# Attention scores from unsplit q and k, query tiles by turns in the two row halves of TensorE

**Trace summary.** The page is one execution under the profiler, slowest core; times in us unless marked ns, Lnnn a source line. Parts: engine busy times, 40 slices in busy tenths (PEclk is TensorE's granted clock), DMA queues, the critical chain, the costliest instruction groups (busy, mean ns, idle before and its releaser), DMA issues.

```text
span 921.7 us, 14295 instructions
## 1 busy us (share of the span) xinstructions
PE 894.9 (97%) x5032; PEld 802.1 (87%) x5032; DVE 521.8 (57%) x1285; ACT 370.1 (40%) x998; POOL 178.4 (19%) x187
## 2 busy tenths in 40 slices
PE   6788999999999999999999999999999999999998
PEld 4667989889899898989989889899898898998996
DVE  5987787786543454743626827636368267264331
ACT  5666655555242233613506416224165153251320
POOL 4665733332031400000005220000033200000000
PEclk9878999999999999999999999999999999999999
DMA  6466545451131124132124342321242333303102
GB/s 189 154 196 214 163 133 186 128 180 51 57 109 58 53 82 140 46 115 92 58 82 136 92 152 78 115 92 45 82 137 90 115 128 94 113 1 114 58 30 74
DMA packets 58326, 97.46 MB, mean 106 GB/s; under 512 B 8816, under 2 KB 29456, under 8 KB 58256
## 3 DMA queue, kind: packets, MB, share of 16 engines
q1 hardware_dynamic: 54224, 80.03, 27.2%
q10 hardware_dynamic: 4032, 16.52, 5.7%
HBM read 72.85 MB, written 23.67 MB: 105 GB/s over the span
## 4 chain that ended last, share of the span: by engine, by line
PE 83%; DVE 5%; DMA 5%; POOL 3%; issue 2%; ACT 1%; SPq 1%; DVEq 0%; POOLq 0%
PE bank L1146 31%; PE bank L1128 19%; PE bank L1081 11%; PE bank L1090 11%; PE bank L1063 4%; PE bank L1031 3%; PE bank L1048 3%; DMA stage<-w 3%; POOL wc_lo L569 2%; DMA acc_dram<-acc 1%; PE bank L1071 1%; DVE probs L860 1%; DVE sums_eps L874 1%; ACT w_hi L600 0%; DVE acc L813 0%
## 5 line engine op out<-in xcount | busy, mean ns | idle before, releaser
L1128 PE MATMUL bank<-xc_hi,wc_hi 128*128 128x384 f32 x504 | 170.2, 338 | 2.6 <-ACT snap L633 2.4
L1128 PE MATMUL bank<-xc_hi,wc_lo 128*128 128x384 f32 x504 | 169.3, 336 | 0.0
L1146 PE MATMUL bank<-w_hi,hs_hi 128*128 128x512 f32 x432 | 168.3, 390 | 1.0 <-DVE hs_lo L805 1.0
L1128 PE MATMUL bank<-xc_lo,wc_hi 128*128 128x384 f32 x504 | 169.2, 336 | 0.0
L1146 PE MATMUL bank<-w_hi,hs_lo 128*128 128x512 f32 x432 | 168.4, 390 | 0.0
L1146 PE MATMUL bank<-w_lo,hs_hi 128*128 128x512 f32 x432 | 168.3, 390 | 0.0
L633 ACT ACTIVATE snap<-bank 128x384 f32<-128x384 f32 x108 | 52.9, 489 | 229.3 <-PE bank L1128 229.1
L813 DVE SCALAR_TENSOR_TENSOR acc<-bank,share,acc 128x512 f32<-128x512 f32 x54 | 40.4, 748 | 138.8 <-PE bank L1146 138.8
L569 POOL TENSOR_TENSOR wc_lo<-stage,wc_hi 128x256 fp32r<-128x256 f32 x36 | 28.2, 810 | 433.4 <-DVE w_sums L762 433.4
L1128 PEld LDWEIGHTS bank<-xc_hi,wc_hi 128*128 128x128 f32 x504 | 95.1, 189 | 6.0 <-ACT snap L633 3.9
L805 DVE SCALAR_TENSOR_TENSOR hs_lo<-snap,hs_hi 128x384 fp32r<-128x384 f32 x108 | 63.5, 588 | 60.4 <-ACT hs_hi L643 58.8
(11 more groups left out here) (87 smaller groups left out, 1485.2 us busy)
## 6 DMA issues: line engine op xcount, KB each, us to landing
stage<-w SPq DMA_DIRECT2D x128, 128.0 KB, 2.7
qk_raw<-qk ACTq DMA_DIRECT2D x28, 576.0 KB, 4.2
acc_dram<-acc SPq DMA_DIRECT2D x54, 256.0 KB, 2.0
acc<-acc_dram SPq DMA_DIRECT2D x54, 256.0 KB, 2.9
xs<-x_dram SPq DMA_DIRECT2D x16, 768.0 KB, 5.2
inv_bc<-inv_dram SPq DMA_DIRECT2D x32, 144.0 KB, 3.0
x_dram<-x SPq DMA_DIRECT2D x4, 1152.0 KB, 6.1
out<-acc SPq DMA_DIRECT2D x18, 256.0 KB, 2.0
```

Of the source, the lines that this page charges most:

```text
L1128: last = pe.matmul(ps[:, 0:GROUP], wt[:, w], xt[:, at], start=first and k == 0 and m == 0, stop=k == HALF_K - 1 and m == 2, skip_group_che ...
L1146: last = pe.matmul(y_later[t % 2][:, :], ht[:, h], wt[:, f * DM:(f + 1) * DM], start=at == 0 and m == 0, stop=at == FT - 1 and m == 2)
```

**Starting point.**

| | us |
|---|---|
| median of three runs | 917.22 |
| lowest, highest | 914.86, 917.44 |
| the profiled execution: time, span | 923.48, 921.7 |
| busy in it: TensorE | 894.9 (97%) |
| VectorE | 521.8 (57%) |
| ScalarE | 370.1 (40%) |
| GpSimd | 178.4 (19%) |

**Task.**

```python
scores = scale * np.matmul(q, k.transpose(0, 1, 3, 2))          # 32 heads, 576 x 576, depth 64
mask = (rel >= 0) & (rel < 128)
scores = np.where(mask, scores + bias[None], -1e9)
scores = scores - np.max(scores, axis=-1, keepdims=True)
attn = np.exp(scores)
attn = attn / (np.sum(attn, axis=-1, keepdims=True) + 1e-09)
x = np.matmul(attn, v)                                          # then to 2304 x 512
...
for e in range(4):                                              # w1[e]: 512 x 1024, w2[e]: 1024 x 512
    h = np.maximum(x @ w1[e], 0.0)
    out += p[:, e:e + 1] * (h @ w2[e])
```

**Patch.** The scores of all heads are made from unsplit float32 q and k of depth 64. Both are loaded twice, to rows 0 to 63 and 64 to 127 of a buffer, as heads from 2 on had them before; tiles 0, 2 and 4 use the lower numbered 64 rows of the array and tiles 1 and 3 the others, in the order 0, 1, 2, 3, 4, and the two groups write to different PSUM banks. The split of q and k, with its buffers, goes from ScalarE, VectorE and GpSimd. TensorE multiplies zeros eight times before the first scores. There are four q/k buffers in place of three, all loaded whole and first; v comes in one padded transfer in place of two; two other loads and the shares move a little in order; `w_sums` gets memory of its own.

```diff
-SLOTS = [(0, 1), (2, 3), (4,)]
+SLOTS = [(0, 2), (1, 3), (4,)]
+BANK_OF = {u: b for b, units in enumerate(SLOTS) for u in units}
...
-RAW = 2
-QKBUFS = 3
+QKBUFS = 4
+IDLE = 8
...
         def load_qk(eng, n):
-            back = n - QKBUFS
-            if back >= RAW:
-                eng.wait_ge(q_lo_done, back + 1 - RAW)
-                eng.wait_ge(k_lo_done, back + 1 - RAW)
-            else:
-                need(eng, scores_ready[2], back + 1)
-            rows = DH if n < RAW else P
-            eng.dma_start(qk_raw[n % QKBUFS][0:rows, :], qk[n:n + 1, 0:rows, :].rearrange("a d s -> (a d) s"))\
+            need(eng, scores_ready[2], n - QKBUFS + 1)
+            eng.dma_start(qk_raw[n % QKBUFS][:, :], qk[n:n + 1, :, :].rearrange("a d s -> (a d) s"))\
                .then_inc(qk_in[n % QKBUFS], 16)
...
             for n in range(QKBUFS):
                 load_qk(sp, n)
-            sp.wait_ge(v_zeroed, VBUFS)
+            sp.dma_start(share[:, :], dp).then_inc(dp_in, 16)
             load_v(0)
+            load_v(1)
             for c in range(STAGES):
                 load_chunk(c)
-            load_qk(sp, QKBUFS)
-            load_v(1)
-            sp.dma_start(share[:, :], dp).then_inc(dp_in, 16)
...
-            def q_low(n):          # GpSimd
-                pool.tensor_tensor(lower, qk_raw[n % QKBUFS][DH:P, 0:SEQ], lower.bitcast(F32),
-                                   ALU.subtract).then_inc(q_lo_done, 1)
-            def k_low(n):          # GpSimd
-                pool.tensor_tensor(k_lo[n % 2][:, :], qk_raw[n % QKBUFS][:, SEQ:2 * SEQ],
-                                   k_hi[n % 2][:, :].bitcast(F32), ALU.subtract).then_inc(k_lo_done, 1)
-            def make_q_hi(n):      # ScalarE
-                act.activation(q_stack[n % 2][:, :], qk_raw[n % QKBUFS][:, 0:SEQ], ACT.Copy).then_inc(q_hi_done, 1)
-            def make_k_hi(n):      # VectorE
-                dve.tensor_copy(k_hi[n % 2][:, :], qk_raw[n % QKBUFS][:, SEQ:2 * SEQ]).then_inc(k_hi_done, 1)
...
+            dve.memset(pt[:, 0:P], 0.0).then_inc(idle_set, 1)
...
-            def scores(n, b):
-                par = n % 2
-                if n < RAW:
-                    pe.wait_ge(qk_in[n % QKBUFS], (n // QKBUFS + 1) * 16)
-                else:
-                    pe.wait_ge(q_lo_done, n + 1 - RAW)
-                    pe.wait_ge(k_lo_done, n + 1 - RAW)
-                need(pe, scores_read[b], n)
-                for i, u in enumerate(SLOTS[b]):
-                    ...
-                    for m, keys_half in enumerate((k_hi, k_lo)):
-                        last = pe.matmul(out_s, q_stack[par][:, q0:q0 + ROWS[u]],
-                                         keys_half[par][:, k0:k0 + keys], start=m == 0, stop=m == 1)
-                last.then_inc(scores_ready[b], 1)
+            def scores(n, banks):
+                raw = qk_raw[n % QKBUFS]
+                pe.wait_ge(qk_in[n % QKBUFS], (n // QKBUFS + 1) * 16)
+                for b in banks:
+                    need(pe, scores_read[b], n)
+                for u in sorted(chain(*(SLOTS[b] for b in banks))):
+                    b = BANK_OF[u]
+                    at, half = SLOTS[b].index(u) * SPAN, slice(b % 2 * DH, (b % 2 + 1) * DH)
+                    q0, k0, keys = u * P, max(u - 1, 0) * P, COL1[u] - COL0[u]
+                    last = pe.matmul(s_bank(n, b)[0:ROWS[u], at:at + keys], raw[half, q0:q0 + ROWS[u]],
+                                     raw[half, SEQ + k0:SEQ + k0 + keys], start=True, stop=True)
+                    if u == SLOTS[b][-1]:
+                        last.then_inc(scores_ready[b], 1)
...
-            for b in range(3):
-                scores(0, b)
+            pe.wait_ge(idle_set, 1)
+            for i in range(IDLE):
+                pe.matmul(bank[5][:, 0:P], pt[:, 0:P], pt[:, 0:P], start=True, stop=True)
+            scores(0, (0, 1, 2))
+            pe.wait_ge(ident_made, 2)
+            pe.wait_ge(pt_pad_set, 1)
             for j in range(STEPS):
                 if live(j + 1):
-                    scores(j + 1, 0)
-                    scores(j + 1, 1)
-                    if j + 1 <= S2_ALONE:
-                        scores(j + 1, 2)
+                    scores(j + 1, (0, 1, 2) if j + 1 <= S2_ALONE else (0, 1))
...
                 if live(j + 1) and j + 1 > S2_ALONE:
-                    scores(j + 1, 2)
+                    scores(j + 1, (2,))
```

More of the change, by code:

```diff
@@ L111, with attention_experts @@
 VBUFS = 2
-RAW = 2
-QKBUFS = 3
-def attention_experts(nc, qk, va, vb, dp, w1, w2, out):
+QKBUFS = 4
+IDLE = 8
+def attention_experts(nc, qk, va, dp, w1, w2, out):
     ctx = ExitStack()
@@ L126, in attention_experts @@
         stage = [sb(f"stage{s}", CHUNK) for s in range(STAGES)]
[L127 to L130, removed]
+        w_sums = sb("w_sums", len(W_SUMS) * CHUNK)
         acc = [sb(f"acc{t}", DM) for t in range(TILES)]
@@ L176, in attention_experts @@
         place = ExitStack()
-        qk_raw = [sb(f"qk_raw{i}", 2 * SEQ, stack=place) for i in range(2)] + qk_raw
+        qk_raw = [sb(f"qk_raw{i}", 2 * SEQ, stack=place) for i in range(QKBUFS)]
         v_raw = [sb(f"v_raw{i}", VCOLS, stack=place) for i in range(VBUFS)]
-        q_stack = [sb(f"q_stack{i}", SEQ, F32R, place) for i in range(2)]
-        k_hi = [sb(f"k_hi{i}", SEQ, F32R, place) for i in range(2)]
-        k_lo = [sb(f"k_lo{i}", SEQ, F32R, place) for i in range(2)]
         bias = sb("bias", HEADS * SPAN, stack=place)
@@ L220, in attention_experts @@
         inv_out = [sem(f"inv_out{i}") for i in range(INV_SLOTS)]
-        v_zeroed = sem("v_zeroed")
+        idle_set = sem("idle_set")
         dist_made = sem("dist_made")
@@ L227, in attention_experts @@
         pt_pad_set = sem("pt_pad_set")
-        q_hi_done, k_hi_done = sem("q_hi_done"), sem("k_hi_done")
-        q_lo_done, k_lo_done = sem("q_lo_done"), sem("k_lo_done")
         scores_ready = [sem(f"scores_ready{j}") for j in range(len(SLOTS))]
@@ L274, in live @@
             return 0 <= n < NHEAD
-        def v_here(eng, n):
-            eng.wait_ge(v_zeroed, VBUFS)
-            eng.wait_ge(v_in[n % VBUFS], (n // VBUFS + 1) * 32)
         def hook(j, n, piece):
@@ L378, in load_v @@
                 need(sp, o_ready[1], n - VBUFS + 1)
[L379 to L382, removed]
+                sp.dma_start(v_raw[n % VBUFS][:, :], va[n:n + 1, :, :].rearrange("a p c -> (a p) c"))\
+                  .then_inc(v_in[n % VBUFS], 16)
             def load_chunk(c):
@@ L465, in _ @@
                     keep_x((j - ALONE) // HEADS)
+                if j > 2 and live(j - 1):
+                    load_v(j - 1)
                 if live(j - 2):
                     store_inv(j - 2)
[L468 to L473, removed]
                     load_inv(j - 2)
                 for c in FIRST_CHUNKS.get(j + 1, ()):
-                    if c >= CHUNKS:
+                    if STAGES <= c:
                         load_chunk(c)
@@ L527, in _ @@
                 .then_inc(dist_made, 1)
-            for i in range(VBUFS):
-                pool.memset(v_raw[i][:, VCOLS - DH:VCOLS], 0.0).then_inc(v_zeroed, 1)
             pool.memset(ident[:, :], 0.0).then_inc(ident_made, 1)
@@ L534, in _ @@
                                base=0, pattern=[[-1, P]], channel_multiplier=1).then_inc(ident_made, 1)
-            def q_low(n):
[L538 to L542, removed]
-                pool.tensor_tensor(lower, qk_raw[n % QKBUFS][DH:P, 0:SEQ], lower.bitcast(F32),
-                                   ALU.subtract).then_inc(q_lo_done, 1)
-            def k_low(n):
-                pool.wait_ge(k_hi_done, n + 1 - RAW)
-                pool.wait_ge(q_lo_done, n + 1 - RAW)
-                pool.tensor_tensor(k_lo[n % 2][:, :], qk_raw[n % QKBUFS][:, SEQ:2 * SEQ],
-                                   k_hi[n % 2][:, :].bitcast(F32), ALU.subtract).then_inc(k_lo_done, 1)
             def weights_lo(c):
@@ L569, in quad_lo @@
                     pool.tensor_tensor(wc_lo[:, cols], src, wc_hi[:, cols].bitcast(F32), ALU.subtract).then_inc(done, 1)
-            pool.wait_ge(ident_made, 2)
             for j in range(STEPS):
-                if live(j + 2) and j + 2 >= RAW:
-                    q_low(j + 2)
-                    k_low(j + 2)
                 for c in FIRST_CHUNKS.get(j, ()):
@@ L583, in _ @@
         def _(act):
-            def make_q_hi(n):
-                act.wait_ge(qk_in[n % QKBUFS], (n // QKBUFS + 1) * 16)
-                need(act, scores_ready[2], n - 1)
-                act.activation(q_stack[n % 2][:, :], qk_raw[n % QKBUFS][:, 0:SEQ], ACT.Copy).then_inc(q_hi_done, 1)
             def group_hi(r, k):
@@ L651, in exponents @@
                 par = n % 2
-                for u in range(UNITS):
-                    act.wait_ge(scores_read[u // 2], n + 1)
+                for u in chain(*SLOTS):
+                    act.wait_ge(scores_read[BANK_OF[u]], n + 1)
                     row = probs[par][0:ROWS[u], PCOL[u]:PCOL[u + 1]]
@@ L672, in _ @@
```

(37 more changed lines are left out.)

**Effect.** Change in run time: +2.0%.

The changed kernel takes 935.93 us (median of four runs, 934.08 to 938.15) against 917.33 for the kernel before: ratio 1.0204, 95% interval 1.0168 to 1.0239. It is 18.6 us slower where 7 us faster were forecast.

The account below looks back on a forecast made before the run. VectorE was taken to bound heads 0 to 11, TensorE the kernel from about 82 us. Casts -7 us, start -3, dearer scores +3 make -7 us from 917.33: 910 us predicted, range 902 to 917.

Parts of the forecast that it names:

- TensorE is the limit from about 82 us on: Stage with expert work: TensorE bounds it, as its pieces follow one another without gaps in the chain of waits.
- Twenty heads lose 0.15 us each in that stage, 3 us: Scores beside expert work: unsplit float32 takes 1.27 us a head instead of 1.12, costing 3 us over twenty heads.
- the 0.6 taken from the column halves of the products with v: Scores beside expert work: row halves overlap like the attention products' column halves, factor 0.6, 0.95 us for four tiles.
- The first stage, ahead of the first expert product, gains 10 us: Heads 0 to 11, without expert work: VectorE is the limit; 7 us from dropped casts and 3 us at the start.
- The 3 us at the start: Start: GpSimd subtractions go and zeros raise TensorE's pace, against a larger first load; 3 us gained net.
- their 7 us: First stage: about ten k_hi casts of 848 ns leave nearly full VectorE; 7 us counted of their 8.5.
- The way to the other side: Scores beside expert work: halves don't overlap, 1.81 us a head, 14 us given back, 921 us; slower overall got 0.11.
- TensorE at its slow clock as the limit of the first stage: First stage: another possible loss, TensorE at its slow clock throughout, leaving 913 us; no chance of its own given.

**Why the prediction was wrong.**

The main cause of the slowdown is the scores in the stage where expert products stand between the parts of a step and TensorE is the limit: from the first expert product to the last product with v that stage took 180.2 us against 166.5 and 166.6 in two profiles of the kernel before, 13.7 us more. With the split scores put back for heads 10 to 31 alone, the stage took 169.5 us and the kernel 918.9 us, the time of before, against 935.9 for the changed kernel; a step beside expert work was 7.56 us again, where the changed kernel had 8.37. (In the traces of these two kernels 5.0 us of the difference stand already at the first expert product; what brought these is not shown.)

**TensorE is the limit from about 82 us on: right.** 18 steps there grew by 13.75 us in the chain of waits, and the stage by 13.6.

**Twenty heads lose 0.15 us each in that stage, 3 us: this step failed.** The mechanism behind it was right: row halves overlap, four tiles take 1.06 us by turns in two halves and 1.52 over the full rows in series. The ratio is 0.70, not the 0.6 taken from the column halves of the products with v (and 0.6 of the 1.49 us that the four tiles' 896 columns come to in series, by the prediction's own reckoning, is 0.90, not the 0.95 of the sum). The sum then stopped at the scores. Measured were about 0.8 us in most steps (0.81 in the one read here), in three parts:

- the four tiles, 1.06 us where 0.95 was forecast and 0.94 was spent before;
- the fifth tile alone, 0.47 us where 0.32 was forecast from its columns and 0.18 was spent before;
- the expert products behind both, 0.39 us more in all, which the prediction left out.

The third part is seen on the weight loads. The first two lines are of the kernel before, the load of the first weights of the scores and their matmul; the others are of the changed kernel around the four tiles, matmuls (PE) and weight loads (PEld), idle time in brackets:

```profile
155.67 0.19 PEld L1031 LDWEIGHTS bank<-k_hi,q_stack 128*128 128x128 f32 x1
155.84 0.22 PE L1031 MATMUL bank<-k_hi,q_stack 128*128 128x128 f32 x1
```
```profile
159.03 0.34 PE L1010 MATMUL bank<-xg_lo,w_hi 128*128 128x384 f32 x1
159.30 1.13 PE L959 MATMUL bank<-qk_raw 64*128 64x128 f32 x8
160.36 0.44 PE L1010 MATMUL bank<-xg_hi,w_hi 128*128 128x384 f32 x1
```
```profile
158.86 0.19 PEld L1010 LDWEIGHTS bank<-xg_lo,w_hi 128*128 128x128 f32 x1
159.30 0.73 PEld L959 LDWEIGHTS bank<-qk_raw 64*128 64x128 f32 x8 [0.25 <-issue]
160.36 0.19 PEld L1010 LDWEIGHTS bank<-xg_hi,w_hi 128*128 128x128 f32 x1 [0.33 <-issue]
160.47 0.19 PEld L1010 LDWEIGHTS bank<-xg_hi,w_lo 128*128 128x128 f32 x1
```

Before, the first weights of the scores were loaded 0.17 us ahead of their matmul, during the expert product, and the loads around the scores had no gaps. Now, when the shape goes from 128*128 to 64*128 or back, the load starts with its matmul (159.30 and 160.36 in both views), so a load that was hidden stands in the open. The first expert product behind the scores takes 0.44 us instead of 0.34, and the twelve take 2.29 us instead of 2.09: 0.2 us for each of the two returns in a step. With the same unsplit products over 128 rows this went away behind the four tiles (2.08 us for twelve products) and stayed behind the fifth, whose weights have 64 columns (2.28 us). Net, the halves are worth 0.24 us a step: it took 8.37 us with them and 8.61 us with the scores over 128 rows.

The Trainium skill, page "TensorEngine Tiling (Array Packing)", section "Key Properties", says that changing the tiling mode, not just the tile, drains TensorE; the trace agrees at the changes to tiles of 64 rows and back, with idle weight loads of 0.25 and 0.33 us. The fifth tile in split form, 128 rows by 64 columns, had no such gap, and no run shows what made the difference. The same section says that different tiles can execute weight loads and matmuls in parallel; the trace agrees, with 1.06 us against 1.52.

**The first stage, ahead of the first expert product, gains 10 us (7 for VectorE's casts, 3 at the start): this step failed as well.** The 3 us at the start came about: the first store of the reciprocals went out at 18.2 us, against 20.6 and 20.8 in two profiles of before. The casts went, too (VectorE busy 27.07 us of 40, from 36.86), but their 7 us were not won: the eight steps from there to the ninth store took 47.9 us, against 49.5 and 47.5. The prediction took VectorE for the only limit and passed over a part of the change: in a step SyncE now waits for the store of the reciprocals to land before it issues chunks and v (the diff above leaves these lines out). With only that order put back the eight steps took 42.6 us, the first expert product came at 68.5 us, 9.7 and 13.5 us ahead of the two profiles of before, and the kernel took 928.9 us, 7.1 less. About 3 us of that were lost again, as the stage behind grew from 180.2 to 183.5 us; there TensorE was idle for 1.6 us behind a store of the reciprocals that landed late and then made twelve expert products in 3.6 us instead of 2.29. With the split scores put back, too, the same order moved the first expert product by 0.6 us alone (74.4 to 73.8), so its 10.9 us in the other pair can't all be put down to the queue.

**The way to the other side named 921 us, by halves that don't overlap.** They overlap; the loss came from the returns to the expert products, from the fifth tile and from the first stage.

**TensorE at its slow clock as the limit of the first stage: true only of its two ends.** From 30.9 to 69.0 us the chain of the changed kernel runs through SyncE's queue, and the granted clock from 30 to 70 us was 0.93. From 11 to 30 and from 70 to 79.4 us the chain lies mostly on TensorE, and the granted clock was 0.58 and 0.56. The pieces from 70.05 to 78.97 us took 8.9 us; the same pieces later in the run, at a granted clock of 1.00, take 5.0, so about 3.9 us (an estimate from these rows) were lost to the clock there. With the queue's old order the granted clock was 1.00 from 40 to 80 us, so that run moved the queue and the clock at once.

Put together, against the second profile of before, the changed kernel's trace is 1.2 us later at the first expert product, 13.7 longer to the last product with v and 3.4 longer from there to the end, 18.3 us of span. The forecast was 10 us earlier, 3 us longer and nothing: the two failed steps missed by about 11 us each. The last part is the same code and differs by up to 3.8 us among all profiles; what moves it stays open. With the queue's order and the split scores for heads 10 to 31 both put back, the rest of the change was worth 4.2 us (915.0 against 919.2, ratio 0.994, interval 0.990 to 0.998).

**What to carry to other kernels.**

Price a small matmul between large ones with its neighbours: look whether the next weights are still loaded ahead when the tile's shape changes, and count what the large products behind it lose (here 0.2 us at each return). Work taken from the busiest engine of a stage is won only if the next limit lies well below it; here that was a queue that waits for a store before it issues anything else, at 5.6 to 6.4 us a step. Read every part of a diff that reorders such a queue as a term of the sum.

**What the runs showed of the hardware that was not expected.**

- With the scores over all 128 rows, the fifth tile, 128 rows by 64 columns in unsplit float32, took 0.47 us, and the next weight load came after 0.28 us of idle time; in the split form, of the same shape, it took 0.18 us and the next load had no gap. The two differ in type and in the number of passes; which of them matters was not tried.
- With GpSimd's subtractions of the split gone, a VectorE operation over five columns became quicker. The first group is of the kernel before (20 to 82 us), the second of the changed kernel (20 to 79 us): 762 against 252 ns. In the second profile of before one of them ran from 57.88 to 59.31 us beside a subtraction of 57.87 to 59.28 us; with both parts put back, those beside the subtraction into `k_lo` took 1.32 us and ended within 0.03 us of it, and the others took 0.15 to 0.42.

```profile
L874 DVE SCALAR_TENSOR_TENSOR sums_eps<-sums 128x5 f32<-128x5 f32 x10 | 7.6, 762 | 0.1
```
```profile
L813 DVE SCALAR_TENSOR_TENSOR sums_eps<-sums 128x5 f32<-128x5 f32 x9 | 2.3, 252 | 0.1
```

- Behind the zeros TensorE went at its fast pace only for a while (no run left the zeros out). In the chain of the changed kernel the second scores took 0.90 us for five matmuls; the third, behind stretches in which the chain lies on VectorE (9.2 to 11.1 us), took 2.90 for nine, and the granted clock was 0.58 from 11 to 30 us.

```profile
1.05 3.78 PE bank L1083 x16
...
8.32 0.90 PE bank L959 x5
...
11.10 2.90 PE bank L959 x9
```
